# Group 0's second product in fp32 from unsplit operands, its weight splits moved behind group 0's third product, and a new written order

## The edit

The operands of `project` in group 0 are no longer split. TensorE multiplies `g_sb` (fp32) by the staged w_out (fp32) with plain fp32 matmuls, two in each block. `gated_hi` and `gated_lo` return at once for group 0, and the waits on them are counted from group 1 on. The four pieces of w_out become pieces 16 to 19 in the order of splitting (before 6 to 9), but are fetched where they were. They stay in slots 8, 9, 14 and 15 until `project` 0,7 is done, so the last two pieces of w_ch2, which are written over them, wait for `m_o`. `FILL` loses its three entries of group 0. `FIRST` and `AFTER` are another list nearly throughout; the lines of them that the prediction speaks of are in the diff, and the rows of the engines stand below it.

```diff
-        TAKEN = (list(range(ch1 + half)) + [ch2, ch1 + half, ch2 + 1, ch1 + half + 1, ch1 + half + 2]
-                 + list(range(ch2 + 2, NP)))
+        TAKEN = [*range(N_IN), *range(ch1, ch1 + half), ch2, ch1 + half, ch2 + 1, ch1 + half + 1, ch1 + half + 2,
+                 ch2 + 2, ch2 + 3, *range(N_IN, ch1), ch2 + 4, ch2 + 5]
-        SLOT = [*range(4, 16), 3, 0, 12, 13, 14, 15, 1, 2, 3, 1]
+        SLOT = [4, 5, 6, 7, 10, 11, 12, 13, 3, 0, 12, 13, 6, 7, 1, 2, 8, 9, 14, 15, 3, 1]
+        def unsplit(j):
+            i = TAKEN.index(N_IN + j // 2)
+            return i, staged(i)[:, j % 2, :]
...
+            ("gate", 0, 4): [("load_v", 4)],
+            ("project", 0, 2): [("fetch", 11), ("weights", 6)],
+            ("conv", 0, 6): [("fetch", 12), ("weights", 7)],
+            ("gate", 0, 6): [("fetch", 13)],
...
+            ("norm", 0): [("k", 3), ("ke", 2), ("load_w", 5), ("middle", 3), ("r", 3)],
+            ("turn", 0): [("fetch", 14), ("kv", 2), ("scan1", 3)],
...
             def gated_hi(q):
                 n, j = q // JF, q % JF
+                if n == 0:
+                    return
...
                     act.wait_ge(ld_st[SLOT[n]], arrived(n))
+                    if TAKEN[n] >= ch2 + 4:
+                        act.wait_ge(m_o, JF)
...
             def gated(q):
-                if q >= 2:
-                    dve.wait_ge(s_ghi, q - 1)
-                    dve.wait_ge(s_glo, q - 1)
+                if JF + 2 > q >= 2:
+                    dve.wait_ge(m_o, q - 1)
+                elif q >= 2:
+                    dve.wait_ge(s_ghi, q - JF - 1)
+                    dve.wait_ge(s_glo, q - JF - 1)
...
-            FILL = {("turn", 0, 0): 6, ("turn", 0, 1): 4, ("hidden2", 0, 0): 3,
-                    ("turn", 1, 0): 7, ("turn", 1, 1): 4, ("hidden2", 1, 0): 3,
+            FILL = {("turn", 1, 0): 7, ("turn", 1, 1): 4, ("hidden2", 1, 0): 3,
...
                 elif kind == "project":
                     j = item[2]
-                    pe.wait_ge(s_ghi, n * JF + j + 1)
+                    if n == 0:
+                        i, raw = unsplit(j)
+                        pe.wait_ge(ld_st[SLOT[i]], arrived(i))
+                        pe.wait_ge(s_g, j + 1)
+                        for e in range(G):
+                            last = pe.matmul(acc[e][:, 0:DM], g_sb[j % 2][:, e * P:(e + 1) * P], raw,
+                                             start=j == 0, stop=j == JF - 1)
+                            if j == JF - 1 and e == 0:
+                                last.then_inc(m_tile0, 1)
+                        last.then_inc(m_o, 1)
+                        continue
+                    pe.wait_ge(s_ghi, (n - 1) * JF + j + 1)
```

More of the change, by code:

```diff
@@ L362, in rwkv_mlp_kernel @@
-        AFTER = {
[L363 to L391, removed]
-            ("hidden2", 0, 10): [("sc", 4), ("scan2", 5)],
-            ("project2", 0, 8): [("load_w", 6), ("weights", 21), ("x", 4), ("y", 4), ("mid", 5), ("sums", 5)],
-            ("hidden2", 0, 11): [("k", 5), ("middle", 5), ("r", 5)],
-            ("result", 0): [("kv", 4), ("mask", 5), ("state", 4), ("load_k", 6), ("row_k", 6), ("sc", 5)],
-            ("hidden", 1, 2): [("ruk", 5), ("load_r", 6)],
@@ L402, in rwkv_mlp_kernel @@
             ("project", 1, 4): [("y", 5)],
-            ("norm", 1): [("middle", 6), ("w", 6)],
+            ("gate", 1, 7): [("ru", 7)],
+            ("project", 1, 7): [("w", 6)],
             ("hidden2", 1, 0): [("scan1", 6)],
-            ("hidden2", 1, 2): [("scan2", 6)],
-            ("project2", 1, 0): [("ru", 7)],
-            ("hidden2", 1, 3): [("bv", 6), ("load_v", 7)],
-            ("project2", 1, 1): [("r", 6), ("sums", 6), ("mid", 6)],
-            ("hidden2", 1, 5): [("w", 7)],
-            ("project2", 1, 3): [("x", 5)],
@@ L426, in rwkv_mlp_kernel @@
+            ("hidden", 2, 5): [("ruk", 8)],
+            ("gate", 2, 4): [("load_v", 8)],
+            ("project", 2, 2): [("load_r", 8)],
+            ("project", 2, 3): [("row_r", 8)],
             ("hidden", 2, 7): [("w", 8)],
@@ L428, in rwkv_mlp_kernel @@
             ("project", 2, 5): [("x", 7)],
[L429 to L430 removed]
+            ("norm", 2): [("late", 1, 10), ("scan1", 8), ("late", 1, 11)],
             ("turn", 2): [("kv", 7), ("k", 8)],
[L432 to L436 removed]
@@ L464, in rwkv_mlp_kernel @@
[L464 to L471 removed]
+            ("result", 1): [("r", 8)],
@@ new lines, in rwkv_mlp_kernel @@
+            ("hidden2", 2, 10): [("y", 8)],
+            ("project2", 2, 8): [("x", 8)],
+            ("hidden2", 2, 11): [("row_r", 9), ("sums", 9), ("mask", 9), ("sc", 9), ("load_w", 10)],
+            ("project2", 2, 9): [("bv", 9)],
+            ("conv", 3, 0): [("state", 8)],
+            ("hidden", 3, 1): [("kv", 8)],
+            ("gate", 3, 2): [("w", 10)],
+            ("gate", 3, 4): [("load_r", 10), ("middle", 9), ("middle", 10)],
+            ("project", 3, 4): [("r", 10), ("row_k", 10)],
@@ L476, in rwkv_mlp_kernel @@
-            ("gate", 4, 7): [("x", 11)],
-            ("project", 4, 5): [("y", 11)],
+            ("gate", 4, 4): [("row_r", 11)],
+            ("project", 4, 4): [("y", 11)],
             ("norm", 4): [("late", 3, 9), ("late", 3, 10)],
-            ("turn", 4): [("late", 3, 11)],
+            ("turn", 4): [("late", 3, 11), ("middle", 11)],
+            ("hidden2", 4, 1): [("x", 11)],
             ("conv", 5, 3): [("late", 4, 8)],
```

158 lines of the change are left out of this document (82 added, 76 removed), and 13 rows, old and new, of tables (AFTER, FIRST).

## The computation

```python
# 1. recurrence over 768 steps, batch 2, 8 heads of 48:
cur = einsum('bhd,bhe->bhde', u[None] * kt, vt)
y[:, :, t] = einsum('bhd,bhde->bhe', rt, state + cur)
state = wt[:, :, :, None] * state + einsum('bhd,bhe->bhde', kt, vt)
# 2. x = y as (2, 768, 384); w_in 384 x 1024, w_out 1024 x 384
h = maximum(x @ w_in, 0)
conv_out = sum of 3 taps: conv_w[k] * h shifted by k - 1 in the sequence
x = (h * sigmoid(conv_out)) @ w_out
# 3. w_ch1 384 x 1536, w_ch2 1536 x 384
xn = (x - mean) / sqrt(var + 1e-6) * g_ln
out = x + maximum(xn @ w_ch1, 0) @ w_ch2
```

## The kernel as it stood

| | us |
|---|---|
| median of three runs | 354.61 (354.42 to 355.73) |
| the profiled execution, its own time | 354.46 |
| its span, first to last instruction | 352.7 |
| TensorE matmul busy | 337.0 (96%) |
| VectorE busy | 247.3 (70%) |
| ScalarE busy | 140.8 (40%) |
| GpSimd busy | 71.4 (20%) |
| mean granted TensorE clock | 1.00 |

### One profiled run, no edit

The page is one execution under the profiler, slowest core; times in us unless marked ns, Lnnn a source line. Parts: engine busy times, 40 slices in busy tenths (PEclk is TensorE's granted clock), DMA queues, the critical chain, the costliest instruction groups (busy, mean ns, idle before and its releaser), DMA issues.

```text
span 352.7 us, 8635 instructions
## 1 busy us (share of the span) xinstructions
PE 337.0 (96%) x3227; PEld 318.6 (90%) x3227; DVE 247.3 (70%) x531; ACT 140.8 (40%) x343; POOL 71.4 (20%) x162
## 2 busy tenths in 40 slices
PE   7987988989999999999999999999999999999996
PEld 6866877989999899999899999999999999998996
DVE  4997998895788668677875787787787612676212
ACT  2226974613366312275311176312275212663120
POOL 5653001144330205100204210314040010100100
DMA  9999150904254410243432353040000010000101
GB/s 154 221 232 334 47 159 2 245 5 97 26 70 82 93 22 2 35 50 45 77 91 43 45 88 54 3 112 2 2 4 2 4 43 0 2 1 1 46 0 46
DMA packets 89252, 22.80 MB, mean 65 GB/s; under 512 B 83423, under 2 KB 87674, under 8 KB 89210
## 3 DMA queue, kind: packets, MB, share of 16 engines
q1 hardware_dynamic: 87984, 21.84, 31.1%
q10 hardware_dynamic: 1226, 0.41, 0.6%
HBM read 19.87 MB, written 2.36 MB: 63 GB/s over the span
## 4 chain that ended last, share of the span: by engine, by line
PE 83%; DVE 8%; issue 3%; DMA 2%; POOL 1%; ACT 1%; DVEq 0%; ACTq 0%; POOLq 0%
PE hid L616 13%; PE hid L620 12%; PE hid L617 11%; PE acc L628 8%; PE acc L629 8%; PE acc L636 4%; PE acc L635 4%; PE pair_a L1387 3%; PE pair_a L628 2%; PE y_ps L1424 2%; DVE cg L1091 2%; PE pair_a L629 2%; PE pair_b L629 2%; PE pair_b L628 1%; PE pair_b L636 1%
## 5 line engine op out<-in xcount | busy, mean ns | idle before, releaser
L1070 ACT ACTIVATE g_hi<-hid 128x256 fp32r<-128x256 f32 x60 | 23.0, 383 | 104.3 <-PE acc L636 89.6
L1305 DVE SCALAR_TENSOR_TENSOR g_lo<-hid,g_hi 128x256 fp32r<-128x256 f32 x60 | 25.1, 418 | 48.2 <-ACT g_hi L1070 48.1
L616 PE MATMUL hid<-xc_hi,w_hi 128*128 128x256 f32 x216 | 57.0, 293 | 1.8 <-DVE xc_lo L1285 1.0
L617 PE MATMUL hid<-xc_hi,w_lo 128*128 128x256 f32 x216 | 54.5, 281 | 0.0
L1091 DVE SCALAR_TENSOR_TENSOR cg<-h_all,cols,cg 128x256 f32<-128x256 f32 x96 | 46.3, 482 | 9.0 <-ACT cg L1022 8.2
L616 PEld LDWEIGHTS hid<-xc_hi,w_hi 128*128 128x128 f32 x216 | 40.7, 189 | 4.9 <-ACT xc_hi L1053 2.6
L628 PE MATMUL acc<-w_hi,g_hi 128*128 128x384 f32 x120 | 41.3, 344 | 0.0
L617 PEld LDWEIGHTS hid<-xc_hi,w_lo 128*128 128x128 f32 x216 | 40.8, 189 | 0.0
L629 PE MATMUL acc<-w_lo,g_hi 128*128 128x384 f32 x120 | 40.3, 336 | 0.0
L616 PE MATMUL hid<-x_hi,win_hi 128*128 128x258 f32 (+1 forms) x144 | 37.3, 287 | 1.2 <-POOL x_hi L884 1.2
L620 PE MATMUL hid<-xc_lo,w_hi 128*128 128x256 f32 x216 | 37.5, 282 | 0.0
(11 more groups left out here) (205 smaller groups left out, 775.2 us busy)
## 6 DMA issues: line engine op xcount, KB each, us to landing
v_in<-in_v SPq DMA_DIRECT2D x12, 192.0 KB, 4.0
lent<-in_moe_w_ch SPq DMA_DIRECT2D x6, 384.0 KB, 3.3
lent<-in_moe_w_in SPq DMA_DIRECT2D x6, 256.0 KB, 5.7
lent<-in_moe_w_out SPq DMA_DIRECT2D x4, 384.0 KB, 6.5
out<-x SPq DMA_DIRECT2D x8, 192.0 KB, 1.9
w_two<-in_w SPq DMA_DIRECT2D x6, 192.0 KB, 5.4
k_two<-in_k SPq DMA_DIRECT2D x6, 192.0 KB, 5.1
bv<-in_k SPq DMA_DIRECT2D x6, 192.0 KB, 3.2
```

The costliest lines, as they stand in the source:

```text
L616: pe.matmul(out_ps, wh, xh, start=i == 0, stop=False)
L617: pe.matmul(out_ps, wl, xh, start=False, stop=False)
L1070: act.activation(relu_parts(n, j)[0], hid[j % 2][:, 0:GP], ACT.Relu)\
L1305: dve.scalar_tensor_tensor(out=low, in0=hid[j % 2][:, 0:GP], scalar=0.0, in1=high.bitcast(F32), op0=ALU.max, op1=ALU.subtract).then_inc(s_ ...
```

## A guess before measuring

VectorE was taken to set group 0's pace at 2.33 us a block. Terms -3.4, -0.6, -1.0 and +0.8 sum to -4.2, taking 354.46 to 350.3 us; own range 348.8 to 351.7, wider range 348.7 to 353.2.

## On the chip

Faster: a run takes 1.0% less time than it did.

The changed kernel takes 351.76 us, the median of five runs (351.03 to 351.93), against 355.73 for the kernel before in its five (354.42 to 355.96). The ratio is 0.990, with a 95% interval of 0.987 to 0.992. The profiled execution takes 351.07, against 354.46: -3.4.

A forecast was written before the change was run, and what follows sets the result against it.

The forecast's parts named there:

- The fp32 record: Group 0's `project`: a plain fp32 record of 384 columns takes 0.325 us, four records 1.30 a block.
- The last product: End of group 0's `project`: the last fp32 product ends at 50.9 instead of 53.66, gate 7 within 0.1 of need.
- Statistics to `hidden2` 0,0: `norm` and `turn` of group 0: statistics start at 50.5 and `hidden2` 0,0 at 54.3 instead of 57.73.
- could start 0.65 before the last product ends: Start of group 0's `norm`: statistics possible at 50.25, taken as 50.5 because VectorE's last split holds it up slightly.
- The term -3.4: Group 0 up to `hidden2` 0,0: its start moves from 57.73 to 54.3, a gain of 3.4 us.
- `kv` 2 and the copy of v: Group 0 around `hidden2`: `kv` 2 leaves the path, -0.6 us; the earlier copy removes `y` 3's wait, -1.0.
- Late splits: Group 0's `hidden2` stretch: four more splits delay `hidden2` 0,10 by 0.5, like places 0.3; +0.8 us, bounds 0 and 3.5.
- Fetches behind the load of v 4: Pieces 11 to 13, issued from 54.6 to 56: no cost at median landing, some 2.2 us at `hidden2` 0,5 if late.
- Groups 1 to 5: Later groups: same work in slightly other order under a TensorE without slack; 0, bounds -0.5 and +2 us.
- half of it is given back by late splits: Group 0's `hidden2`: late fetches or VectorE's row of five splits cost about 2 us, giving 352.3; chance 0.16.
- new waits in groups 1 to 4: Later groups: the new order brings TensorE waits paid in full; with 2 us, 352.3; chance 0.11.
- the slower case: Group 0's `project`: fp32 at twice the price, 0.64 us a record, costs 10.1 more, giving 360.4; chance 0.04.

The follow-up runs named there:

- E9: The changed kernel again, unedited: 351.92 us median of six runs, ratio 0.993; its profiled execution takes 350.33 with a span of 348.6.
- E2: The kernel before with only group 0's plain fp32 products; order, fillers and places of the later groups' weight splits as before: 352.72 us, ratio 0.995.
- E10: The changed kernel with the splits of w_out pieces 6, 7 and 8 one place earlier, piece 9 left at its place: 351.93 us, ratio 0.992.
- E8: The changed kernel with the splits of w_out pieces 6 to 9 each one place earlier: 351.96 us, ratio 0.992.
- E1: The kernel before with `k` 3, `r` 3 and the v copy moved to `norm` 0, `kv` 2 ahead of `hidden2` 0,0, no group 0 fillers: 353.45 us, ratio 0.994.
- E7: The changed kernel with GpSimd's copy of v for chunk 3 back behind `project2` 0,4: 353.22 us, ratio 0.995.
- E4: The changed kernel with `sums` 4 moved on VectorE to behind the four splits of w_out: 352.18 us, ratio 0.990.
- E5: The changed kernel with the split of w_out piece 16 moved ahead of the sums and middle copy of scan 4: 351.08 us, ratio 0.990.
- E12: The changed kernel with the load of v for chunk 4 behind the fetch of piece 13: 350.94 us, ratio 0.990.
- E3: The changed kernel with the 13 fillers of group 0 put back: 351.59 us, ratio 0.992.

## Afterwards

### Why the prediction was right, and where its terms were off

The mechanism was right, and by the second profile (348.6, -4.1) so was the sum of -4.2. That it came so close is in part luck. In E9 `hidden2` 0,0 comes 3.08 earlier where 3.4 was forecast, the way from there to `hidden2` 1,0 is 1.13 shorter where 0.8 was forecast, and the two misses cancel. Its terms:

- *The fp32 record.* Forecast 0.325 us and 1.30 a block; measured 0.323 and 1.29 (E2). No row showed the fixed part that was taken off three times 0.112, but the price it led to is right, and the second one in the prediction, 1.40 a block, is 0.11 too high. A block with `hidden` takes 2.37, forecast 2.39.
- *The first 31 us.* Forecast 0. The first `hidden` starts at 30.87, before at 30.91.
- *The last product.* Forecast 50.9, measured 51.39. Off were 0.17 from `hidden` 0,7 (45.27 for 45.1) and gate 7, which costs 0.5 where 0.1 was allowed. E10 ties 0.35 of it to the split.
- *Statistics to `hidden2` 0,0.* Forecast 3.8 (50.5 to 54.3), measured 3.76 (51.01 to 54.77). So this stretch had the right length and started 0.5 late. The step "could start 0.65 before the last product ends" failed: it is 0.37 in E8, where VectorE has nothing else to do. The 0.65 is the distance of the two records that the first tile's statistics need not wait for; nothing was left for the result of the record ahead of them to reach VectorE. That VectorE's last split holds them up is refuted for the changed kernel by the same row, though it becomes true in E10. The term -3.4 came to -2.96, and -3.08 in E9's profile (54.65).
- *`kv` 2 and the copy of v.* Forecast -1.6, measured -1.71 behind `hidden2` 0,0 and +0.15 ahead of it (E1), so -1.56. E7 puts the copy alone at 1.36 in the changed kernel.
- *Late splits.* Forecast +0.8. From `hidden2` 0,0 to 1,0 the changed kernel takes 62.11, E1 without them 61.56: +0.55. The place was named rightly (`hidden2` 0,10) and 82.14 for the low half is 0.7 later than the 81.4 forecast. The reason given, GpSimd's lateness, is refuted (E4): the row starts behind a buffer that `project2` 0,5 frees, on ScalarE first, and E5 gets 0.49 of it back with one split.
- *Fetches behind the load of v 4.* No cost forecast, none found (E12).
- *Fillers.* No gain forecast from taking them out. Left in, they would have cost 0.67 (E3).
- *Groups 1 to 5.* Forecast 0, measured +0.7 in the first profile and +0.1 in E9 (89.96 to the end of its span at 348.6, 258.65, before 258.55). The 0.6 between them is the collision below. Both lose 0.2 to 0.3 from `hidden2` 1,0 to 2,0 (52.77 and 52.74, before 52.51), of which E9 makes 0.09 good in group 2 (53.30, before 53.39). The loss of 0.2 isn't the new order's: E2, which has the order of before, shows it (52.72), and E1, which has no fp32 product, doesn't (52.51). In E2 it stands in one place, ahead of `hidden2` 2,0. Before, and then E2:

```profile
172.83 0.99 DVE L1285 TENSOR_TENSOR xc_lo<-hid,xc_hi 128x384 fp32r<-128x384 f32 x2
173.51 0.35 PE L616 MATMUL hid<-xc_hi,w_hi 128*128 128x256 f32 x1 [0.59 <-DVE xc_lo L1285]
```

```profile
170.72 1.02 DVE L1302 TENSOR_TENSOR xc_lo<-hid,xc_hi 128x384 fp32r<-128x384 f32 x2
171.42 0.36 PE L621 MATMUL hid<-xc_hi,w_hi 128*128 128x256 f32 x1 [0.80 <-DVE xc_lo L1302]
```

VectorE starts this low half 0.59 behind the start of its scan before (172.24) and 0.78 behind it in E2 (169.94), with the same instructions around it on VectorE and ScalarE. What it waits for is not shown.

Of the rivals, "half of it is given back by late splits" had its mechanism at a quarter of its price; "new waits in groups 1 to 4" came to 0.7 in one profile and 0.1 in the other, of the 2 us it needed. The clock did not fall where the fillers were, and an fp32 record took 0.323, half of the 0.64 of the slower case and well under the 0.46 from which it would have decided.

### What to carry to other kernels

Before work is put later, look at what stands in front of its new place on every engine that has a part in it: here a row of splits came late since ScalarE stood idle for 4.5 us behind one gate's buffer, and a single split placed ahead of that wait cured it, while removing the wait that the trace named on VectorE cured nothing. Where fp32 inputs are split on engines that set the pace, count the split matmuls against plain fp32 ones: here 1.29 instead of 1.05 us a block on TensorE bought VectorE out of a 2.33 us period. And when an engine's waiting time is filled with useful work, fillers in it begin to cost.
